# Top-32 attention with two feed-forward layers: q and k split into parts, the inverse on GpSimd, the first layer's output formed turned

### Which function is being tuned?

```python
scores = scale * np.matmul(q, k.transpose(0, 1, 3, 2))
kth = np.partition(scores, -32, axis=-1)[..., -32:-31]
scores = np.where(scores >= kth, scores, -1000000000.0)
scores = scores - np.max(scores, axis=-1, keepdims=True)
attn = np.exp(scores)
attn = attn / (np.sum(attn, axis=-1, keepdims=True) + 1e-09)
x = np.matmul(attn, v)           # then (B*S, H*D)
h = x @ moe_w_in;   x = (h - np.tanh(h)) @ moe_w_out
h = x @ moe2_w_in;  y = np.where(h > 0, h, np.exp(np.minimum(h, 0)) - 1) @ moe2_w_out
```

### What was edited?

Three things are changed. First, q and k come raw and are split (ScalarE the high part, GpSimd the low), and the scores are three fp32r products for each half of the keys, the two halves on two halves of TensorE's rows; the first four units still use the raw f32. For tails the q block is widened with zeros, so that both heads accumulate into one block. There is one buffer for the keys where there were two, so the order of the tail units changes. Second, the inverse of the sums is a power of -1 on GpSimd, in the slot in which the sum is formed, where it was a RECIPROCAL on VectorE one slot later. Third, the first layer's output is formed turned (12 matmuls of 256 columns for 6 of 512), is saved and read turned, and the second layer's transposes are gone.

```diff
-        first_row = 0
-        if b == 1:
-            tails(0, 0, 1)
-            two_heads(1, 0, 0)
-            tails(0, 2)
-            two_heads(1, 0, 1)
-            tails(0, 3)
-            two_heads(1, 0, 2)
-            tails(1, 0)
-            two_heads(1, 0, 3)
-            tails(1, 1, 2, 3)
-            first_row = 1
-        elif b == 3:
-            tails(2, 0, 1, 2, 3)
-            tails(3, 0, 1, 2, 3)
-        for r in range(first_row, per):
-            for p in range(heads // 2):
+        rows = list(range(per))
+        if b % 4 == 1:
+            tails(b - 1, *every)
+            for p in every:
+                two_heads(b, rows[0], p)
+            tails(b, *every)
+            rows = rows[1:]
+        elif b % 4 == 2:
+            for r in rows[:-1]:
+                for p in every:
+                    two_heads(b, r, p)
+            tails(b, *every)
+            rows = rows[-1:]
+        elif b % 4 == 3:
+            tails(b, *every)
+        for r in rows:
+            for p in every:
                 two_heads(b, r, p)
...
-    QRING = 4
+    QRING = 3
+    RAW = 4
     SCORES = 5
...
+    Q_RAW = RAW // 2
+    q_blank_slot = {group[0].t - 4: n for n, group in enumerate(qgroups) if group[0].tail}
+    q_split_slot = {group[0].t - 3: n for n, group in enumerate(qgroups) if n >= Q_RAW}
+
+
+    first_use, last_use = {}, {}
     for u in units:
         for h in (2 * u.pair, 2 * u.pair + 1) if u.tail else (u.head,):
             last_use[u.batch, h] = u.t
+            if u.t >= RAW:
+                first_use.setdefault((u.batch, h), u.t)
     k_load_slot = {}
     for b in range(1, B):
-        first = 16 if b == 1 else last_use[b - 2, H - 1] + 1
         for h in range(H):
-            k_load_slot[first + h] = (b, h)
+            k_load_slot.setdefault(last_use[b - 1, h] - 1, []).append((b, h))
+    k_order = sorted(first_use, key=lambda bh: (first_use[bh], bh))
+    k_split_slot = {}
+    for n, bh in enumerate(k_order):
+        k_split_slot.setdefault(first_use[bh] - 3, []).append(n)
+    q_blanks = [n for n, group in enumerate(qgroups) if group[0].tail]
+    k_split_of = {bh: n for n, bh in enumerate(k_order)}
...
-        keys = place("kT_halves", [P, 2, H, HALF])
+        keys_hi, keys_lo, keys_raw = place_split("kT_halves", [P, H, HALF])
         vals = place("v_rows", [P, FULL + 1, PAIRS, 2 * D])
-        q = place("qT_twice", [P, QRING, 2 * P])
+        q_hi, q_lo, q_raw = place_split("qT_twice", [P, QRING, 2 * P])
...
-                sp.dma_start(scratch[tile * P:(tile + 1) * P, :].rearrange("p (c n) -> p c n", c=KC),
-                             y_rows[:, :, x_columns(tile)]).then_inc(y_saved[seq_of[tile] % RING], DMA)
-
-            def load_rows(g, n):
-                sp.dma_start(rows2[:, 0:n, :], scratch[g * BANK:g * BANK + n * P, :].rearrange("(t p) n -> p t n", p=P)
-                             ).then_inc(rows_in, DMA)
+                sp.dma_start(scratch[:, tile * P:(tile + 1) * P].rearrange("(c p) n -> p c n", p=P),
+                             y_turned[:, :, x_columns(tile)]).then_inc(y_saved[seq_of[tile] % RING], DMA)
...
-                pe.wait_ge(q_in[n % QRING], (n // QRING + 1) * 2 * DMA)
-                buf = u.batch % 2
-                if not u.tail:
-                    pe.wait_ge(k_in[buf][u.head], (u.batch // 2 + 1) * 2 * DMA)
+                if u.t < RAW:
+                    pe.wait_ge(q_in[n % QRING], 2 * DMA)
+                    pe.wait_ge(k_in[u.head], 2 * DMA)
+                    products = ((q_raw, keys_raw),)
+                else:
+                    pe.wait_ge(q_split, n - Q_RAW + 1)
+                    pe.wait_ge(k_split, k_split_of[u.batch, 2 * u.pair + 1 if u.tail else u.head] + 1)
+                    products = ((q_hi, keys_hi), (q_hi, keys_lo), (q_lo, keys_hi))
                 after(pe, copied, u.t)
-                for e in (0, 1) if u.tail else (0,):
+                parts = ((0, 2 * u.pair), (1, 2 * u.pair + 1)) if u.tail else ((place_, u.head),)
+                terms = [(e, h, l, r) for e, h in parts for l, r in products]
+                for i, (e, h, l, r) in enumerate(terms):
                     for half in (0, 1):
                         rows = slice(half * D, half * D + D)
-                        if u.tail:
-                            mm = pe.matmul(ps[e * D:(e + 1) * D, half, 0:HALF], q[rows, n % QRING, e * D:(e + 1) * D],
-                                           keys[rows, buf, 2 * u.pair + e, :], start=True, stop=True)
-                        else:
-                            mm = pe.matmul(ps[:, half, 0:HALF], q[rows, n % QRING, place_ * P:(place_ + 1) * P],
-                                           keys[rows, buf, u.head, :], start=True, stop=True)
+                        mm = pe.matmul(ps[:, half, 0:HALF], l[rows, n % QRING, e * P:(e + 1) * P], r[rows, h, :],
+                                       start=(i == 0), stop=(i == len(terms) - 1))
                 mm.then_inc(scored, 1)
...
-                for j in range(GN):
-                    if f == 0 and g > 0:
-                        pe.wait_ge(y_copied, (g - 1) * GN + j + 1)
-                    ts = slice(j * P, (j + 1) * P)
-                    for n, (l, r) in enumerate(((gt_hi, wout_hi), (gt_hi, wout_lo), (gt_lo, wout_hi))):
-                        mm = pe.matmul(ps[:, B_Y + j, :], l[:, i % 2, ts], r[:, f, :],
-                                       start=(f == 0 and n == 0), stop=(f == FC - 1 and n == 2))
+                if f == 0:
+                    after(pe, y_copied, g * GN)
+
+                for c in range(KC):
+                    cs = slice(c * P, (c + 1) * P)
+                    for n, (l, r) in enumerate(((wout_hi, gt_hi), (wout_lo, gt_hi), (wout_hi, gt_lo))):
+                        mm = pe.matmul(ps[:, B_Y + c // 2, c % 2 * N:c % 2 * N + N], l[:, f, cs], r[:, i % 2, :],
+                                       start=(f == 0 and n == 0 and c % 2 == 0), stop=(f == FC - 1 and n == 2 and c % 2 == 1))
...
-            def rows_turn(g, t):
-                pe.wait_ge(rows_in, (g + 1) * DMA)
-                if g == 0 and t == 0:
-                    pe.wait_ge(copied, T)
-                    pe.wait_ge(turned_copied, T)
-                    pe.wait_ge(x_out, EVENTS)
-                if g == 1 and t == 0:
-                    pe.wait_ge(y_copied, TILES)
-                after(pe, yt_split, g * CPB + t if g > 0 else 0)
-                for c in range(KC):
-                    mm = pe.transpose(turned_rows(g, t)[:, c, :], rows2[:, t, c * P:(c + 1) * P], ident[:, :])
-                mm.then_inc(rows_turned, 1)
...
+            def q_high_part(n):
+                sc_e.wait_ge(q_in[n % QRING], (n // QRING + 1) * 2 * DMA)
+                if qgroups[n][0].tail:
+                    sc_e.wait_ge(q_blank, q_blanks.index(n) + 1)
+                high(q_hi[:, n % QRING, :], q_raw[:, n % QRING, :]).then_inc(q_high, 1)
+
+            def k_high_part(n):
+                b, h = k_order[n]
+                sc_e.wait_ge(k_in[h], (b + 1) * 2 * DMA)
+                high(keys_hi[:, h, :], keys_raw[:, h, :]).then_inc(k_high, 1)
...
-                high(y_rows[:, :, x_columns(tiles[g * GN + j])], ps[:, B_Y + j, :].rearrange("p (c n) -> p c n", c=KC)
-                     ).then_inc(y_copied, 1)
-
-            def rows_high(g, t):
-                sc_e.wait_ge(rows_turned, g * CPB + t + 1)
-                high(columns(yt_hi, g % 2, t), turned_rows(g, t)).then_inc(yt_high, 1)
+                high(y_turned[:, :, x_columns(tiles[g * GN + j])], y_banks(j)).then_inc(y_copied, 1)
+
+            def yt_high_part(g, t):
+                sc_e.wait_ge(yt_in, (g + 1) * DMA)
+                high(columns(yt_hi, g % 2, t), raw_columns(t)).then_inc(yt_high, 1)
...
-            def invert(u):
-                i = u.t % 2
-                ve.wait_ge(summed, u.t + 1)
-                after(ve, normed, u.t - 1)
-                nc.vector.reciprocal(rinv[i], sums_eps[i]).then_inc(inverted, 1)
...
+            def blank_q(n):
+                po.wait_ge(scored, qgroups[n - QRING][-1].t + 1)
+                nc.gpsimd.memset(q_raw[:, n % QRING, D:2 * P - D], 0.0).then_inc(q_blank, 1)
+
+            def q_low_part(n):
+                po.wait_ge(q_high, n - Q_RAW + 1)
+                nc.gpsimd.tensor_tensor(q_lo[:, n % QRING, :], q_raw[:, n % QRING, :], q_hi[:, n % QRING, :],
+                                        ALU.subtract).then_inc(q_split, 1)
+
+            def k_low_part(n):
+                b, h = k_order[n]
+                po.wait_ge(k_high, n + 1)
+                if b == 0 and h < RAW:
+                    po.wait_ge(scored, RAW)
+                nc.gpsimd.tensor_tensor(keys_lo[:, h, :], keys_raw[:, h, :], keys_hi[:, h, :], ALU.subtract
+                                        ).then_inc(k_split, 1)
...
-                after(po, inverted, u.t - 1)
+                after(po, normed, u.t - 1)
```

(95 more changed lines are left out.)

36 lines of the change are left out of this document (18 added, 18 removed).

### What does the profiler show before the change?

The page is one execution under the profiler, slowest core; times in us unless marked ns, Lnnn a source line. Parts: engine busy times, 40 slices in busy tenths (PEclk is TensorE's granted clock), DMA queues, the critical chain, the costliest instruction groups (busy, mean ns, idle before and its releaser), DMA issues.

```text
span 1189.4 us, 21470 instructions
## 1 busy us (share of the span) xinstructions
PE 1139.3 (96%) x7448; PEld 909.6 (76%) x7448; DVE 843.0 (71%) x1823; ACT 702.5 (59%) x1631; POOL 499.7 (42%) x814
## 2 busy tenths in 40 slices
PE   3768999999999999999999999999999999999997
PEld 2445777777777777777877789888888888888886
DVE  7999999999999999999999992455322222222121
ACT  3888778788788788877887884444322222222221
POOL 1678555555555555555555561022222222222221
PEclk9768999999999999999999999999999999999999
DMA  5441002201022010002100003430020020010000
GB/s 166 135 140 35 10 15 76 56 14 33 15 57 69 15 32 15 25 21 56 36 13 16 24 1 125 155 111 1 1 71 1 1 71 1 1 53 1 1 36 18
DMA packets 50714, 51.19 MB, mean 43 GB/s; under 512 B 5040, under 2 KB 37808, under 8 KB 50608
## 3 DMA queue, kind: packets, MB, share of 16 engines
q1 hardware_dynamic: 50608, 49.83, 14.0%
HBM read 40.37 MB, written 9.44 MB: 42 GB/s over the span
## 4 chain that ended last, share of the span: by engine, by line
PE 90%; DVE 7%; issue 1%; POOL 1%; ACT 0%; DMA 0%; SPq 0%; POOLq 0%; DVEq 0%
PE ps L517 19%; PE ps L534 17%; PE ps L564 17%; PE ps L581 16%; PE ps L496 7%; PE ps L470 6%; PE ps L481 5%; DVE work L802 4%; DVE best L793 3%; PE ps L482 1%; PE ps L467 1%; PE ps L548 1%; POOL w_in_lo L886 0%; DMA kT_halves<-kT 0%; POOLq L157 0%
## 5 line engine op out<-in xcount | busy, mean ns | idle before, releaser
L793 DVE MAX8 best<-work 128x8 f32<-128x576 f32 x432 | 313.0, 755 | 0.1
L951 POOL TENSOR_TENSOR elu_lo<-elu_h,elu_hi 128x512 fp32r<-128x512 f32 x72 | 93.0, 1292 | 364.4 <-ACT elu_hi L619 364.4
L802 DVE MATCH_REPLACE8 work<-best,work 128x576 f32<-128x576 f32 x288 | 216.6, 752 | 0.0
L866 DVE TENSOR_SCALAR exp_h<-exp_h 128x512 f32<-128x512 f32 x72 | 30.8, 428 | 255.3 <-ACT exp_h L746 255.3
L517 PE MATMUL ps<-xT_hi,w_in_hi 128*128 128x256 f32 x576 | 175.5, 305 | 1.4 <-POOL xT_lo L892 1.4
L746 ACT ACTIVATE exp_h<-ps 128x512 f32<-128x512 f32 x72 | 43.1, 598 | 205.4 <-PE ps L564 205.4
L517 PE MATMUL ps<-xT_lo,w_in_hi 128*128 128x256 f32 x576 | 162.9, 283 | 0.0
L517 PE MATMUL ps<-xT_hi,w_in_lo 128*128 128x256 f32 x576 | 162.5, 282 | 0.0
L517 PEld LDWEIGHTS ps<-xT_hi,w_in_hi 128*128 128x128 f32 x576 | 109.1, 189 | 50.8 <-issue 46.8
L910 POOL TENSOR_SCALAR scores<-scores,bias_and_sums 128x576 f32<-128x576 f32 x144 | 108.4, 752 | 78.7 <-DVE bias_and_sums L809 78.7
L634 ACT ACTIVATE scores<-scores,bias_and_sums 128x576 f32<-128x576 f32 x144 | 112.4, 780 | 22.6 <-POOL bias_and_sums L898 21.4
(11 more groups left out here) (67 smaller groups left out, 2590.4 us busy)
## 6 DMA issues: line engine op xcount, KB each, us to landing
qT_twice<-qT SPq DMA_DIRECT2D x128, 64.0 KB, 2.3
w_in_raw<-w_in SPq DMA_DIRECT2D x8, 1024.0 KB, 5.2
w_out_raw<-w_out SPq DMA_DIRECT2D x8, 1024.0 KB, 5.5
kT_halves<-kT SPq DMA_DIRECT2D x64, 72.0 KB, 2.4
ffn_rows<-y_rows SPq DMA_DIRECT2D x18, 256.0 KB, 2.9
v_rows<-v SPq DMA_DIRECT2D x16, 256.0 KB, 2.7
rows<-ffn_rows SPq DMA_DIRECT2D x4, 1024.0 KB, 5.7
out<-out_rows SPq DMA_DIRECT2D x16, 256.0 KB, 2.5
```

Source lines behind the costliest of these rows:

```text
L793: nc.vector.max(best[:, u.t % 3, 1 + n * EIGHT:1 + (n + 1) * EIGHT], src).then_inc(done, 1)
L802: nc.vector.match_replace(wk[:, u.t % 2, :], best[:, u.t % 3, 1 + n * EIGHT:1 + (n + 1) * EIGHT], src, LOWEST).then_inc(chain if n < 2 els ...
```

### What were the times without the change?

| what | us |
| --- | --- |
| median of 3 runs | 1191.33 |
| the profiled execution, its time | 1191.2 |
| the profiled execution, its span | 1189.4 |
| busy in the span: TensorE / VectorE / ScalarE / GpSimd | 1139.3 / 843.0 / 702.5 / 499.7 |
| busy from 400 to 600 us: TensorE / VectorE / ScalarE / GpSimd | 200.0 / 200.0 / 160.8 / 110.9 |
| busy from 740 to 1190 us: TensorE / VectorE / ScalarE / GpSimd | 442.6 / 133.0 / 127.7 / 93.0 |

### What happened to the run time?

Change in run time: -0.31%.

The changed kernel takes 1187.74 us (median of 8 runs, 1187.25 to 1189.23) beside 1191.33 us (median of 8 runs) for the kernel before on the same chip: ratio 0.9969, 95% interval 0.9961 to 0.9978. It is faster by 3.6 us. The prediction had 1175 us, 16 us less than before; its range, 1167 to 1189, holds the time, but less than a quarter of the forecast gain came.

The account below looks back on a forecast made before the run. VectorE was taken to bound until about 713 us, then TensorE; 8.6 us (RECIPROCAL) and about 9 us (transposes) made 17 to 18, less 1 to 3 for waits: 1175 us, range 1167 to 1189.

Parts of the forecast that it names:

- VectorE sets the pace, with 4.88 us a unit and no idle time; TensorE is close behind at 9.67 us for two slots.: Up to about 713 us: VectorE bounds, two slots taking it 9.76 us against TensorE's 9.67; after that TensorE alone.
- The RECIPROCAL delays VectorE by 0.06 us, 8.6 us over 144 units, all of it on the path.: First layer's units: removing VectorE's RECIPROCAL lets the next MAX8 start 0.06 us sooner, saving 8.6 us over 144 units.
- TensorE then needs about 9.4 us for two slots.: First stage: scores in fp32r take about 0.5 us with start-up, 0.2 less per unit, so TensorE stays below 9.64.
- The y chunk costs the same; I allow 0.05.: First layer's output on TensorE: twelve matmuls of 256 columns cost the same as six of 512 (1.40 us), allowance 0.05.
- The 72 transposes, about 9 us.: Between the layers, on TensorE's path: dropping 72 transposes, 10.8 us busy with overlaps, saves about 9 us.
- ScalarE and GpSimd: 1 to 3 us for waits.: Splitting q and k and the power fit, but ScalarE reaches 88%; VectorE's waits at bursts and batch changes cost 1 to 3 us.
- The strongest way to the other side: Scores on TensorE: fp32r halves not side by side, 0.9 us, two slots 10.2 us, about 1208 us; chance of slower 0.10.

### Why was the prediction wrong?

The main cause: once the first feed-forward layer runs beside the units (from 104 us on), TensorE has no time to spare. From 115 to 700 us the chain of waits is TensorE alone, before and after. So the stage is as long as TensorE's work, and that did not shrink: from the first h chunk to the last unit's scores it took 595.1 us before and 599.1 after. In that stretch the scores of normal units gave 9.1 us, those of the tails took 5.6 and the y chunks 4.1, and the rest grew by 3.4, mostly at its start. The 8.6 us that VectorE saved could not be cashed. The 3.6 us that did come are what the second layer's transposes gave, 6.0 us, less a loss in the first stage.

- "VectorE sets the pace, with 4.88 us a unit and no idle time; TensorE is close behind at 9.67 us for two slots." The 4.88 was right, the pace was not VectorE's alone. The 9.67 was read in a stretch with tail units, whose scores are cheaper (0.65 us for 0.69); for normal units TensorE takes 9.76 us for two slots, exactly VectorE's 9.76. The margin that the prediction counted on wasn't there. The signs lay open: TensorE was as busy as VectorE from 400 to 600 us (200.0 of 200), and the very chain of waits from which 9.67 was read had no VectorE in it.
- "The RECIPROCAL delays VectorE by 0.06 us, 8.6 us over 144 units, all of it on the path." The size was right: with TensorE relieved of one product in each y chunk, RECIPROCAL against power made 1183.37 against 1174.88 us, 8.5 us. "All of it on the path" was wrong: the power put in alone changed nothing (1191.56 us beside 1192.05), and taking it out of the changed kernel made that 1.1 us faster (1186.67).
- "TensorE then needs about 9.4 us for two slots." This is the step that failed. It needs 9.63, as much as VectorE's new 9.64. The start was 0.09 us too low, and the scores in three products take 0.60 us, not the 0.5 estimated: six matmuls in pairs side by side do run at about 0.13 us a pair, but the first of them costs 0.24 us and the change to the next kind of matmul 0.22. The gain is 0.09 us a unit, not 0.2; over the 105 normal units of the stretch above that is 9.1 us.
- Left out of the sum altogether: the 16 tails. Widened with zeros, their scores take 12 matmuls and 0.99 us for 0.65 before, 5.6 us in all, on an engine without room. VectorE shows it from its side: 8.2 us of waits in the two stretches that hold 14 of the tails, 73% of the 11.2 us that VectorE lost in all. Leaving out one product of three in the tails alone gave 2.6 us; raw f32 on quarters of the engine for half of the tails gave 2.7 us. With VectorE at 4.88 us a unit (the split of q and k alone) the same tails cost it 0.1 us or less.
- "The y chunk costs the same; I allow 0.05." It costs 0.02 to 0.05 us more (1.42 to 1.44 us for 1.39 to 1.40), within the allowance, but the sum had no place for it: 4.1 us in the stretch above, 4.8 us over all 144 chunks when y alone was turned. That is more than half of what the transposes give.
- "The 72 transposes, about 9 us." They give about 7.7. The 56 in the second layer gave 6.0 us (0.43 us for each of 14 tiles), fully. The other 16 give 1.7 us at that rate, in a wind-down whose 17 y chunks cost 0.8 us more; TensorE took 0.8 us less from its last scores to the first h2 chunk.
- "ScalarE and GpSimd: 1 to 3 us for waits." They cost something, at the start: VectorE lost 2.6 us ahead of units 3 to 31, where GpSimd also splits the weights; the power on GpSimd takes 0.56 us a unit for the 0.06 that it saves VectorE, and the first h chunk came 0.8 us later. From 20 to 104 us VectorE's MAX8 and MATCH_REPLACE8 were 83% of the chain of waits before, and 15% after, where most of it is GpSimd's work. TensorE's clock came on top in the profiled execution: at 1.2 GHz the first h chunk took 2.93 us for 1.70. Lifting the clock with unused matmuls gave 0.4 us in the median, and nothing against the changed kernel's lowest executions; taking the power off GpSimd's queue for the first 22 units gave 1.1 us. After 115 us neither engine is on the chain of waits.
- The strongest way to the other side, that the two halves don't run side by side, did not happen.

Where the gain went, then. By the profiles the last matmul ended 2.0 us earlier for a forecast of 16. TensorE's last scores came 4.7 us later (0.8 us at the start, 4.0 from the first h chunk on), where the prediction had the stage end about 7 us earlier (8.6 less its allowance for waits): 12 us of the 14. The rest is the transposes, priced 1.3 us too high, and the longer y chunks of the wind-down. The median of the changed kernel is 1.4 us below its profiled execution, so in medians 12.7 us are missing and not 14. That the time fell inside the predicted range is owed to the width of the range and to the transposes; one of the two gains it was built on did not exist.

What stays open: why the tail experiments returned less than TensorE's saving in one case (2.6 of 4.3 us in the medians, 3.4 in the profiles) and all in the other (2.7 of 2.8, 4.1 in the profiles). The changed kernel's own spread, 1187.25 to 1189.23 us, is as large as the differences. Whether the split and the power together, without the turned output, would have cashed a part of VectorE's saving was not run.

### What carries over to other kernels?

When one engine shows no idle time and another shows none either, read both periods over the same kind of work, several periods long, before pricing a saving on one: here 0.09 us in 9.7 decided over 8.6 us. Ask for the chain of waits of the whole stage: here it named TensorE alone. A saving on one of two full engines was worth nothing until the other had room, and then all of it (0 against 8.5 us for the same instruction). On an engine that doesn't wait, every term counts, also that of the rare units: add up its work for the whole stage, before and after, the odd units (here 16 of 144) included, and not only the typical slot. When a stage is measured, mark its end on the engine that sets the pace: the start of VectorE's last unit put 2.1 us into the wrong stage. A cheap instruction moved to another engine can be nine times as long there (0.06 to 0.56 us), which matters where that engine has its own rush.

### What did the runs show of the hardware?

- A power of one column of 128 values (TENSOR_TENSOR 128x1) on GpSimd takes 0.56 us, where an add of the same size takes 0.22 and VectorE's RECIPROCAL delays the next instruction by 0.06:

```profile
L945 POOL TENSOR_TENSOR bias_and_sums<-bias_and_sums 128x1 f32<-128x1 f32 x144 | 80.6, 560 | 12.0
...
L941 POOL TENSOR_SCALAR bias_and_sums<-bias_and_sums 128x1 f32<-128x1 f32 x144 | 31.5, 219 | 13.6 <-ACT scores L664 1.0
```

- Matmuls in fp32r with 64 rows run in pairs on the two halves of TensorE's rows: 288 columns take 0.13 to 0.14 us a pair, and the change from one kind of matmul to the next costs about 0.1 us at each of two steps. TensorE's timeline of a tail in the changed kernel:

```profile
533.31 0.40 PE L495 MATMUL ps<-kT_halves_hi,qT_twice_hi 64*128 64x288 f32 x2
533.54 0.29 PE L495 MATMUL ps<-kT_halves_lo,qT_twice_hi 64*128 64x288 f32 x2
533.68 0.29 PE L495 MATMUL ps<-kT_halves_hi,qT_twice_lo 64*128 64x288 f32 x2
...
534.08 0.29 PE L495 MATMUL ps<-kT_halves_hi,qT_twice_lo 64*128 64x288 f32 x2
534.30 0.39 PE L542 MATMUL ps<-xT_hi,w_in_hi 128*128 128x256 f32 x1
534.52 0.28 PE L542 MATMUL ps<-xT_hi,w_in_lo 128*128 128x256 f32 x1
534.64 0.28 PE L542 MATMUL ps<-xT_lo,w_in_hi 128*128 128x256 f32 x1
```

  The starts lie 0.13 to 0.14 us apart within the group, but 0.23 after its first pair and 0.22 at the change to L542 and after its first matmul. That matmuls on distinct row groups run concurrently is what the Trainium skill says ("TensorE: Matmul & The Clock Gate", section "Part 3: Packing small matmuls — row/col tiling"). The trace agrees: the two halves of each pair start within 0.01 us of each other, and at 0.13 to 0.14 us for 288 columns a pair costs what one matmul on all rows would at its rate (0.12 us for 256 columns).

- TensorE's granted clock at the start of the feed-forward work differed between kernels with much the same work ahead of it. From 96 to 104 us TensorE was busy 5.1 to 6.3 of 8 us in all of them but the one with added matmuls, at a mean granted clock of 0.54 to 0.71. From 104 to 112 us the clock was 1.00 (2.4 GHz) before, with the split alone, with the turned output alone, and in the changed kernel with the RECIPROCAL throughout or in the first 22 units; it was 0.50 (1.2 GHz) in the changed kernel and 0.62 with raw tails. With unused matmuls added, TensorE was busy for all of the 8 us, and the clock was 1.00 in both stretches. At 0.50 the first h chunk took 2.93 us, at 1.00 it took 1.70.
